# Linear attention in chunks, with two MLPs: the state's contribution in three column tiles of 32 per head, 48 value columns, behind the y step

### What does this kernel compute?

```python
def _attn_ref(q, k, v, a_re, a_im):            # (batch, heads, seq, dim) = (4, 8, 768, 48)
    mag = np.sqrt(a_re * a_re + a_im * a_im)
    scale = np.minimum(mag, 0.999) / (mag + 1e-06)
    a_re_n, a_im_n = (a_re * scale, a_im * scale)
    for t in range(S):
        ar, ai = (a_re_n[:, :, t, :, None], a_im_n[:, :, t, :, None])
        new_re = ar * S_re - ai * S_im
        new_im = ar * S_im + ai * S_re
        kv = np.einsum('bhd,bhe->bhde', k[:, :, t], v[:, :, t])
        S_re, S_im = (new_re + kv, new_im)
        y[:, :, t] = np.einsum('bhd,bhde->bhe', q[:, :, t], S_re)

# x = y as (3072, 384); then two MLPs, w_in 384 x 2048 and w_out 2048 x 384 each
x = maximum(0.01 * h, h) @ w_out    with h = x @ w_in
x = elu(x @ moe2_w_in) @ moe2_w_out
```

### What was edited?

In the state step each head's matmul becomes three, one for each column tile of 32 of the 96 key columns, and the moving side has 48 columns where it had 64. The value tile and the state keep 64 columns per head, but their order is new: every head's 48 values now stand at columns 0 to 47, in an odd head with values 32 to 47 ahead of values 0 to 31, and columns 48 to 63 are the pad. Functions `wide` and `narrow` take the parts for the y step out of that layout. VectorE's two operations on the state work on 48 columns per head where they worked on 64; GpSimd sets the state's pads of even heads to zero once. From the third chunk on, the state step is called directly behind the y step of the same chunk; with it, it leaves its own entries in the table of slots.

```diff
@@ -257,10 +257,9 @@
                 else:
                     sp.wait_ge(pads_ready, 1)
                 vt = v[b, :, c * P:(c + 1) * P, :].rearrange("h t d -> t h d")
-                sp.dma_start(vs[:, m % 2, :, 0:DA], vt[:, :, 0:DA]).then_inc(in_v[m % 2], 16)
-                for r in range(2):
-                    sp.dma_start(vs[:, m % 2, r::2, DA + r * DB:DA + (r + 1) * DB], vt[:, r::2, DA:]) \
-                        .then_inc(in_v[m % 2], 16)
+                sp.dma_start(vs[:, m % 2, 0::2, 0:D], vt[:, 0::2]).then_inc(in_v[m % 2], 16)
+                sp.dma_start(vs[:, m % 2, 1::2, 0:DB], vt[:, 1::2, DA:]).then_inc(in_v[m % 2], 16)
+                sp.dma_start(vs[:, m % 2, 1::2, DB:D], vt[:, 1::2, 0:DA]).then_inc(in_v[m % 2], 16)
 
             def load_weights(n):
                 layer, j = divmod(n, FC)
@@ -716,23 +715,24 @@
 
             def decayed(m):
 
-                return magd[:, m % 2].rearrange("d r p -> d p r").unsqueeze(3).broadcast_to([D2, HP, 2, DP])
+                return magd[:, m % 2].rearrange("d r p -> d p r").unsqueeze(3).broadcast_to([D2, HP, 2, D])
 
             def by_pair(x):
-                return x.rearrange("d (p r) e -> d p r e", r=2)
+                return x.rearrange("d (p r) e -> d p r e", r=2)[:, :, :, 0:D]
 
             def sum_state(m):
                 new = split(sum_bank(m)[0:D2, :], H)
                 dve.wait_ge(state_made, m + 1)
                 if first(m):
                     dve.wait_ge(magd_ready, m + 1)
+                    dve.wait_ge(pads_ready, 2)
                     vec.tensor_tensor(by_pair(state[:, m]), by_pair(new), decayed(m), ALU.mult).then_inc(sum_ready, 1)
                 else:
                     if m > B:
                         dve.wait_ge(state_ready, m - B)
                     if m < 2 * B:
                         dve.wait_ge(sum_ready, m)
-                    vec.tensor_tensor(stsum, new, state[:, m % B], ALU.add).then_inc(sum_ready, 1)
+                    vec.tensor_tensor(stsum[:, :, 0:D], new[:, :, 0:D], state[:, m % B, :, 0:D], ALU.add).then_inc(sum_ready, 1)
 
             def next_state(m):
                 dve.wait_ge(sum_ready, m + 1)
@@ -845,6 +845,7 @@
             gp.memset(half[:], -0.5).then_inc(const_ready, 1)
             gp.memset(rest[:], 0.75).then_inc(const_ready, 1)
             gp.memset(endmin[:], 1.0).then_inc(const_ready, 1)
+            gp.memset(state[:].rearrange("d b (p r) e -> d (b p) r e", r=2)[:, :, 0, D:DP], 0.0).then_inc(pads_ready, 1)
 
 
         @block.tensor
@@ -956,6 +957,13 @@
                         ins = mm(bank[:, (h % 4) * P:(h % 4 + 1) * P], k_of(m)[:, h], q_of(m)[:, h], start=True, stop=True)
                     ins.then_inc(scores_made, 1)
 
+            def wide(x, h):
+                return x[:, h, (h % 2) * DB:(h % 2) * DB + DA]
+
+            def narrow(x, h):
+                at = (h - h % 2) * DP + DA + (h % 2) * DB
+                return x.rearrange("p h e -> p (h e)")[:, at:at + 2 * DB]
+
             def y_step(m):
                 out, vals, sc, qs = halves(m)[0], vs[:, m % 2], scm_of(m), q_of(m)
                 pe.wait_ge(in_v[m % 2], 48 * (m // 2 + 1))
@@ -968,20 +976,20 @@
                 for c in range(2):
                     for g in range(4):
                         h = 4 * c + g
-                        ins = mm(out[DA * g:DA * (g + 1), c * P:(c + 1) * P], vals[:, h, 0:DA], sc[:, h], start=True,
+                        ins = mm(out[DA * g:DA * (g + 1), c * P:(c + 1) * P], wide(vals, h), sc[:, h], start=True,
                                  stop=first(m))
                     for g in range(4 if not first(m) else 0):
                         h = 4 * c + g
-                        ins = mm(out[DA * g:DA * (g + 1), c * P:(c + 1) * P], state[:, m % B, h, 0:DA], qs[:, h], start=False,
+                        ins = mm(out[DA * g:DA * (g + 1), c * P:(c + 1) * P], wide(state[:, m % B], h), qs[:, h], start=False,
                                  stop=True)
                 for r in range(2):
                     for g in range(4):
                         h = 2 * g + r
-                        ins = mm(out[DA * g:DA * (g + 1), 2 * P:3 * P], vals[:, h, DA:], sc[:, h], start=r == 0,
+                        ins = mm(out[DA * g:DA * (g + 1), 2 * P:3 * P], narrow(vals, h), sc[:, h], start=r == 0,
                                  stop=r == 1 and first(m))
                     for g in range(4 if not first(m) else 0):
                         h = 2 * g + r
-                        ins = mm(out[DA * g:DA * (g + 1), 2 * P:3 * P], state[:, m % B, h, DA:], qs[:, h], start=False,
+                        ins = mm(out[DA * g:DA * (g + 1), 2 * P:3 * P], narrow(state[:, m % B], h), qs[:, h], start=False,
                                  stop=r == 1)
                 ins.then_inc(y_made, 1)
 
@@ -993,8 +1001,10 @@
                     pe.wait_ge(turned, m + 1)
                     pe.wait_ge(magd_ready, m + 1)
                 for h in range(H):
-                    ins = mm(sum_bank(m)[0:D2, h * DP:(h + 1) * DP], rot[:, 1, h].rearrange("p r d -> p (r d)"),
-                             vs[:, m % 2, h], start=True, stop=True)
+                    keys = rot[:, 1, h].rearrange("p r d -> p (r d)")
+                    for g in range(D2 // DA):
+                        ins = mm(sum_bank(m)[DA * g:DA * (g + 1), h * DP:h * DP + D], keys[:, DA * g:DA * (g + 1)],
+                                 vs[:, m % 2, h, 0:D], start=True, stop=True)
                 ins.then_inc(state_made, 1)
 
             def judge():
@@ -1027,10 +1037,12 @@
                     up(n)
                 for m in chunks_at(a, 957, (-229, -221, -36, 132, 613, 854, 1222, 1480)):
                     y_step(m)
+                    if 2 <= m and not end(m):
+                        state_step(m)
                 if (n := item_at(a, -41)) is not None:
                     down(n)
-                for m in chunks_at(a, 980, (-303, -235, -45, 201, 566, 832, 1234, 1465)):
-                    if not end(m):
+                for m in chunks_at(a, 980, (-303, -235)):
+                    if m < 2:
                         state_step(m)
 
             with pe.If(is_weak(pe)):
```

### Where does the old version spend its time?

The page is one execution under the profiler, slowest core; times in us unless marked ns, Lnnn a source line. Parts: engine busy times, 40 slices in busy tenths (PEclk is TensorE's granted clock), DMA queues, the critical chain, the costliest instruction groups (busy, mean ns, idle before and its releaser), DMA issues.

```text
span 1046.0 us, 17995 instructions
## 1 busy us (share of the span) xinstructions
PE 1010.8 (97%) x6926; PEld 907.4 (87%) x6926; DVE 680.1 (65%) x1361; ACT 575.9 (55%) x1089; POOL 3.2 (0%) x21
## 2 busy tenths in 40 slices
PE   2889999999999999999999999999999999999998
PEld 1779999988888888888888999999999999999997
DVE  7999988887777777777753376445445444454443
ACT  8988877776666667666643365323333233333332
POOL 1000000000000000000000000000000000000000
PEclk8899999999999999999999999999999999999999
DMA  7564343222222232223200244001010010010000
GB/s 151 105 121 101 70 54 78 45 39 39 61 39 39 39 69 39 38 40 76 54 1 1 79 133 144 1 1 61 1 53 9 1 61 1 16 46 1 31 1 34
DMA packets 176044, 51.57 MB, mean 49 GB/s; under 512 B 151504, under 2 KB 172112, under 8 KB 175952
## 3 DMA queue, kind: packets, MB, share of 16 engines
q1 hardware_dynamic: 175952, 50.35, 22.4%
HBM read 40.89 MB, written 9.44 MB: 48 GB/s over the span
## 4 chain that ended last, share of the span: by engine, by line
PE 91%; DVE 5%; issue 1%; ACT 1%; DMA 1%; SPq 0%; ACTq 0%; DVEq 0%
PE ph L866 37%; PE acc L886 33%; PE even L886 5%; PE odd L996 2%; PE even L948 2%; PE odd L948 2%; PE even L956 2%; PE odd L956 2%; PE even L971 1%; PE chain L898 1%; PE even L980 1%; PE even L975 1%; PE even L984 1%; PE chain L918 1%; DMA wraw<-in_moe_w_out 1%
## 5 line engine op out<-in xcount | busy, mean ns | idle before, releaser
L374 ACT CAST g_hi<-gf 128x512 fp32r<-128x512 f32 (+2 forms) x208 | 122.4, 588 | 219.0 <-PE even L886 128.9
L866 PE MATMUL ph<-x_hi,w_lo 128*128 128x512 f32 (+2 forms) x624 | 235.1, 377 | 0.0
L866 PE MATMUL ph<-x_lo,w_hi 128*128 128x512 f32 (+2 forms) x624 | 234.6, 376 | 0.0
L866 PE MATMUL ph<-x_hi,w_hi 128*128 128x512 f32 (+2 forms) x624 | 233.6, 374 | 0.0
L366 ACT ACTIVATE gx<-ph 128x512 f32<-128x512 f32 (+2 forms) x208 | 117.8, 566 | 157.2 <-PE ph L866 156.7
L571 DVE TENSOR_TENSOR g_lo<-gf,g_hi 128x512 fp32r<-128x512 f32 (+2 forms) x208 | 134.6, 647 | 105.3 <-ACT g_hi L374 104.1
L866 PEld LDWEIGHTS ph<-x_hi,w_lo 128*128 128x128 f32 x624 | 117.6, 188 | 19.2
L866 PEld LDWEIGHTS ph<-x_lo,w_hi 128*128 128x128 f32 x624 | 117.7, 189 | 16.8
L866 PEld LDWEIGHTS ph<-x_hi,w_hi 128*128 128x128 f32 x624 | 117.8, 189 | 16.2
L886 PE MATMUL acc<-g_hi,w_hi 128*128 128x512 f32 (+2 forms) x336 | 128.8, 383 | 0.3 <-DVE g_lo L571 0.2
L886 PE MATMUL acc<-g_hi,w_lo 128*128 128x512 f32 (+2 forms) x336 | 121.3, 361 | 0.0
(11 more groups left out here) (216 smaller groups left out, 1541.3 us busy)
## 6 DMA issues: line engine op xcount, KB each, us to landing
wraw<-in_moe_w_out SPq DMA_DIRECT2D x32, 192.0 KB
gate<-in_a_re SPq DMA_DIRECT2D x24, 192.0 KB, 4.1
gate<-in_a_im SPq DMA_DIRECT2D x24, 192.0 KB, 4.1
qk<-in_q SPq DMA_DIRECT2D x24, 192.0 KB, 3.1
qk<-in_k SPq DMA_DIRECT2D x24, 192.0 KB, 3.7
rot<-hidden SPq DMA_DIRECT2D x6, 768.0 KB, 5.8
out<-res SPq DMA_DIRECT2D x5, 768.0 KB, 4.3
wraw<-in_moe_w_in SPq DMA_DIRECT2D x48, 64.0 KB
```

Source lines behind the costliest of these rows:

```text
L374: sc.copy(gs[0][:, n % 2, 0:size], gf[:, n % 2, 0:size]).then_inc(g_hi, 1)
L866: ins = mm(ph[n % 2][:, 0:size], ws[hi][:, j, 0, kc * P:(kc + 1) * P], xs[lo][:, T % 2, kc, 0:size], start=i == 0, stop=i == KC * len(PART ...
```

### What were the times without the change?

| what | value |
|---|---|
| median of 3 runs | 1051.13 us (1049.59 to 1131.32) |
| the profiled execution: span | 1046.0 us |
| TensorE matmul busy | 1010.8 us (97%) |
| TensorE weight load busy (overlaps matmul) | 907.4 us (87%) |
| VectorE busy | 680.1 us (65%) |
| ScalarE busy | 575.9 us (55%) |
| TensorE's share of the chain that ended last | 91% |
| state step's matmuls, busy in all | 27.0 us + 3.4 us |

### What did the forecast say?

The prediction took TensorE to bound the kernel; +0.7 us for tiles, -1.8 us for the joint and perhaps 0.5 us gained from VectorE sum to about -1.6 us, from 1051.1 to 1049.5 us, range 1041 to 1057 us.

### Did it help?

The kernel now needs 0.52% less time.

The change makes the kernel faster by half a per cent: 1042.15 us median (1039.47 to 1042.55, 7 runs) against 1048.45 us for the kernel before, timed again beside it. The ratio is 0.9948, with a 95% interval of 0.9936 to 0.9959. The kernel before had 1051.13 us in its first three runs; the comparison goes by the ratio, about -5.5 us. The profiled execution shrank by 5.9 us, from 1046.0 to 1040.1 us.

A forecast was written before the change was run, and what follows sets the result against it.

The forecast's parts named there:

- TensorE bounds the steady part: Whole kernel: TensorE is 97% busy and never idle around the state step, so the step's cost there sets the end.
- the tiles are an even trade: State step on TensorE: 48 loads of 32 columns cost 1.34 us for 1.30 us, +0.7 us over 18 chunks.
- second alternative: State step: loads of different column tiles overlap, step about 0.7 us, time 1039 us; no chance of its own given.
- the cut from 64 to 48 moving columns saves nothing: State step on TensorE: moving columns take less than the weight loads and hide behind them, so the cut gains nothing.
- the new place takes a joint away: Behind the y step: one change of shape goes away, about 0.1 us, 18 times, -1.8 us.
- the early part gains 0.5 us: 60 to 100 us, where TensorE waits 4.2 us for VectorE: shorter state operations give perhaps 0.5 us over a few chunks.

### Why was the prediction right in direction and short in size?

**The main cause.** The kernel is faster because the state step takes 0.79 us of TensorE instead of 1.30 us: three column tiles of 32 work side by side, one record every 16.4 ns, where 96-wide records came every 81 ns. Two runs show it. The same change with whole heads in place of tiles is slower than the kernel before, 1055.9 us against 1046.6 us. The same 48 small records with one tile after the other take 1.85 us a step, 38.5 ns each, and the kernel takes 1058.4 us.

**That TensorE bounds the steady part: right.** The stretch from the last y records to the next MLP item shrank from 2.11 to 1.40 us, by 0.71 us, and that came off the time step by step: the kernel gained 0.74 us with each of the 11 state steps between 204 and 479 us, 8.1 us in all, and kept them to the end.

**That the tiles are an even trade, 48 loads at 28 ns for 16 at 81 ns: wrong, and this is the step that failed.** The price was a slope through the mean lengths of a load (109 ns for 32 columns, 165 ns for 96), taken as a cost that is paid one load after the other. Lengths of overlapping records are no such cost: the 48 loads were as long as forecast, 110 ns, and the step took 0.79 us and not 1.34 us. The y step next to it already ran one record of 128 moving columns every 27.5 ns in four tiles, and each of its tiles got one in 4 x 27.5 = 110 ns; scaled to 48 columns and three tiles that is 27.5 x 48/128 x 4/3 = 13.8 ns, near the 16.4 ns measured. The forecast named this case only as its second alternative, loads of different tiles that overlap, with a step of 0.7 us and a time of 1039 us, and put it outside its range. The Trainium skill, "TensorEngine Tiling (Array Packing)", section "Key Properties", says that different tiles can execute weight loads and matmuls in parallel; the trace agrees, with 16.4 ns for tiles in turn and 38.5 ns for one tile after the other.

**That the cut from 64 to 48 moving columns saves nothing: right for the whole head, wrong for the tiles.** With whole heads and 48 columns the step with its joints stayed at 2.09 us against 2.11 us. With tiles, 64 columns take 1.00 us a step and 48 take 0.79 us, and the kernel with 64 was at a ratio of 0.9983 where the change was at 0.9948. With three tiles in turn the moving columns set the pace: 1.27 times the step for 1.33 times the columns.

**That the new place takes a joint away, 0.1 us: right in kind, three times too small.** With the tiles in the old slots the stretch from y step to MLP item took 1.71 us, in the new place 1.40 us: 0.31 us. In its old slot the small-tile step has a change of shape on both sides and the y step one behind it; directly behind the y step, which has tiles of the same width, one change is left of these three. With whole heads the place saved only 0.02 us of that stretch (0.07 us a step by the gain from chunk to chunk), for there the two steps differ in shape. The Trainium skill, "TensorEngine Tiling (Array Packing)", section "Key Properties", also says that changing the tiling mode drains the engine; the trace agrees, with 0.33 us from a y group to the next shape and 0.22 us to the same shape.

**That the early part gains 0.5 us: wrong in sign.** The prediction looked at VectorE's shorter operations (they did shrink, 0.68 to 0.55 us) and not at the order. It also took all 4.2 us of TensorE's idle time from 60 to 100 us for waits on VectorE; 2.7 us are that, 1.4 us are a wait on ScalarE. In the first 204 us, where TensorE still waits for the two at some places, the change lost 2.2 us, where 7 steps at 0.74 us would have gained 5.2 us. TensorE's waits from 57 to 206 us grew from 5.4 to 10.1 us. Of chunk 3 the state step now comes ahead of the decay transposes that ScalarE and VectorE wait for; these start 0.5 us later, TensorE then stands idle 2.4 us instead of 1.1 us, and in the profile its clock fell to 1.2 GHz for 3.4 us behind that. The end of that idle time hangs on VectorE, 5.1 us after the decay transposes began, before and after; the step had filled 1.3 us of it. For chunks 4 and 7 the step now comes after the y step instead of ahead of it; VectorE waits 2.4 us for it in all, where its waits for state steps were 0.4 us. TensorE waits 1.3 us longer at 106 us, since chunk 4's step no longer fills that time, and 0.7 us at 173 us, where it did not wait before. (For chunks 2 and 5 the order turned too, and no such wait shows.) With the steps of chunks 2 to 7 back in their old slots the kernel took 1037.2 us, a ratio of 0.9910, against 0.9948 for the change, with intervals that don't meet; that shows that the order is the cause. How it divides between chunk 3 and the others was not settled: with chunk 3 alone put back the ratio was 0.9932.

**The sum.** Forecast -1.6 us, measured about -5.5 us. In the profiles, 18 steps at 0.74 us would be -13.3 us, of which 7.4 us were not had or given back in the first 204 us. Two errors of opposite sign, each larger than the forecast itself, left the time inside the range of 1041 to 1057 us, near its fast end. That was luck: the step alone, without the early loss, would have left the range.

### What carries over to other kernels?

Price small matmuls in column tiles from a neighbour in the trace that already runs in tiles, by the step from start to start, and scale it with the moving columns and the number of tiles in turn; the length of one record or load says nothing of it. Let successive matmuls use different tiles, and set groups of the same tile shape next to each other. When a step is moved next to another, look in the table of the start-up part, and not only of the steady part, at who waits for it, what it now stands ahead of, and whether it filled a wait where it stood: here moving only the later steps was worth more than moving them all.

### What did the runs show of the hardware that was not expected?

- The pace of small matmuls depends on the order of the tiles: 38.5 ns per record with one tile after the other, 16.4 ns with three tiles in turn, with the same operands and 48 moving columns. The Trainium skill, "TensorE: Matmul & The Clock Gate", section "Wait — 56ns, not 53.3ns?", says that start to start never drops below about 25 ns; here it was 16.4 ns a record over 48 records in three tiles. If the figure counts records, the measurement decides; a float32 matmul of the program is two records, so per matmul it is 33 ns, and which of the two the figure counts no run here shows.
- With the float32 records 96 columns wide, 48 moving columns and 64 take the same time (2.09 and 2.11 us with the joints); with tiles they don't (0.79 and 1.00 us).
- The granted clock fell to 1.2 GHz for 3.4 us at different places in kernels whose work up to there was nearly alike: at 51 us in the profiles of before, of the change and of two others, and not there in four others, where the decay transposes of 57 us then came 1.1 to 1.8 us earlier. In seven of the eight profiles it also stood at 1.2 GHz from about 21 to 35 us, and in one, the fastest kernel's, it did not, and fell at 64 us instead. In the change it fell after an idle stretch of 2.4 us at 82 us; the kernel with one tile after the other idled as long there and its clock did not fall. So a single profile of this start-up carries about 2 us of chance, and orders are told apart by the ratios of several timed runs. What decides the fall was not tried.
